# The rounded copy and remainder of a finished attention head, one step later for three heads of four

## The edit

For all but the last head of a turn, the rounded copy on ScalarE and the remainder on GpSimd are issued in step `u == 4` in place of `u == 3`. For the last head of a turn they stay in `u == 3`. They are still the last thing that ScalarE and GpSimd do in their step.

```diff
+def split_now(c):
+
+    j, u = finished(c)
+    return j if j is not None and u == (4 if j < HB - 1 else 3) else None
...
@@ gpsimd, step()
-                if u == 3:
-                    x_lo(it, out_head)
+                if split_now(c) is not None:
+                    x_lo(it, split_now(c))
@@ scalar, step()
-                if finished(c)[1] == 3:
-                    x_hi(it, finished(c)[0])
+                if split_now(c) is not None:
+                    x_hi(it, split_now(c))
```

## What the kernel has to compute

```python
# q, k, v: (2, 8, 768, 64); centroids: (8, 16, 64)
q_assign = np.argmax(np.einsum('bhsd,hcd->bhsc', q_n, c_n), axis=-1)
k_assign = np.argmax(np.einsum('bhsd,hcd->bhsc', k_n, c_n), axis=-1)
mask = q_assign[:, :, :, None] == k_assign[:, :, None, :]
scores = np.where(mask, scale * np.matmul(q, k.transpose(0, 1, 3, 2)), -1e9)
attn = np.exp(scores - np.max(scores, axis=-1, keepdims=True))
attn = attn / (np.sum(attn, axis=-1, keepdims=True) + 1e-09)
attn_out = np.matmul(attn, v)                      # (2, 8, 768, 64)
x = attn_out.transpose(0, 2, 1, 3).reshape(1536, 512)
x = ((x @ w1) * (x @ w2) @ w3) @ w_out             # 512 -> 1024 -> 1024 -> 512
h = x @ w_in                                       # 512 -> 2048
g = np.maximum(h, 0.0) + alpha * np.minimum(h, 0.0)
out = g @ w_out2                                   # 2048 -> 512
```

## Where the time went without the edit

| | |
|---|---|
| time, median of 3 runs | 823.55 us (822.79 to 825.05) |
| time of the profiled execution | 824.03 us |
| its span | 822.2 us |
| TensorE (PE) busy | 769.5 us (94%) |
| VectorE (DVE) busy | 427.3 us (52%) |
| ScalarE (ACT) busy | 337.7 us (41%) |
| GpSimd (POOL) busy | 187.8 us (23%) |
| mean granted TensorE clock | 0.988 of full |
| steps of the attention | from about 83 to about 330 us of the span |

### One profiled run, no edit

The page is one execution under the profiler, slowest core; times in us unless marked ns, Lnnn a source line. Parts: engine busy times, 40 slices in busy tenths (PEclk is TensorE's granted clock), DMA queues, the critical chain, the costliest instruction groups (busy, mean ns, idle before and its releaser), DMA issues.

```text
span 822.2 us, 12330 instructions
## 1 busy us (share of the span) xinstructions
PE 769.5 (94%) x4290; PEld 713.6 (87%) x4290; DVE 427.3 (52%) x704; ACT 337.7 (41%) x679; POOL 187.8 (23%) x210
## 2 busy tenths in 40 slices
PE   5999989888998988859999999999999999999998
PEld 4878978787887978759999999999999999999997
DVE  5233978688887987543221213447544444444442
ACT  5224968678786878442211213343112111112111
POOL 2210464857658567320000000000000000000000
PEclk9999999999999999979999999999999999999999
DMA  8835265472654421511000000334001001001001
GB/s 275 155 119 119 73 130 116 97 153 68 144 123 88 116 68 30 132 52 52 1 1 1 0 0 25 104 102 129 1 1 39 0 1 39 0 0 38 1 1 38
DMA packets 62292, 54.07 MB, mean 66 GB/s; under 512 B 31008, under 2 KB 49456, under 8 KB 62256
## 3 DMA queue, kind: packets, MB, share of 16 engines
q1 hardware_dynamic: 62256, 53.58, 26.3%
HBM read 31.50 MB, written 3.19 MB: 42 GB/s over the span
## 4 chain that ended last, share of the span: by engine, by line
PE 65%; POOL 15%; DMA 6%; DVE 5%; issue 3%; SPq 3%; ACT 2%; POOLq 1%; ACTq 0%; DVEq 0%
PE slot L564 53%; PE acc L564 11%; DMA xo<-xf 4%; POOL xf L511 4%; POOL xf L507 3%; DVE pl L1109 2%; POOL xl L517 1%; POOL oh L486 1%; DVE nm L1103 1%; PE slot L627 1%; PE slot L678 1%; POOL v L460 1%; POOL c L478 1%; ACT ph L885 1%; POOL c L479 1%
## 5 line engine op out<-in xcount | busy, mean ns | idle before, releaser
L564 PE MATMUL slot<-xh,w 128*128 128x384 f32 (+1 forms) x1024 | 276.3, 336 | 0.0
L564 PEld LDWEIGHTS slot<-xh,w 128*128 128x128 f32 x1024 | 186.7, 188 | 2.3
L564 PE MATMUL slot<-xl,w 128*128 (+1 forms) x512 | 172.3, 336 | 0.0
L1003 ACT CAST gh<-gf 128x384 fp32r<-128x384 f32 x64 | 32.9, 514 | 204.2 <-PE acc L564 178.2
L1109 DVE TENSOR_TENSOR pl<-slot,ph 128x384 fp32r<-128x384 f32 x192 | 97.4, 548 | 29.0 <-ACT ph L885 28.8
L627 PE MATMUL slot<-ident,pf 128*128 128x128 f32 x576 | 86.0, 281 | 27.1 <-DVE pl L1109 26.9
L627 PEld LDWEIGHTS slot<-ident,pf 128*128 128x128 f32 x576 | 66.0, 142 | 44.9 <-DVE pl L1109 41.9
L1103 DVE TENSOR_REDUCE nm<-slot 128x1 f32<-128x768 f32 x96 | 90.8, 946 | 21.4 <-PE slot L564 21.0
L564 PEld LDWEIGHTS slot<-xl,w 128*128 128x128 f32 x512 | 96.0, 188 | 2.3
L877 ACT ACTIVATE pf<-slot,nm 128x768 f32<-128x768 f32 x96 | 87.8, 914 | 16.1 <-DVE nm L1103 16.0
L885 ACT CAST ph<-slot 128x384 fp32r<-128x384 f32 x192 | 84.3, 486 | 13.2 <-PE slot L627 11.9
(11 more groups left out here) (121 smaller groups left out, 1116.7 us busy)
## 6 DMA issues: line engine op xcount, KB each, us to landing
stage<-in_moe_w SPq DMA_DIRECT2D x16, 256.0 KB, 3.1
stage<-in_moe_w_in SPq DMA_DIRECT2D x16, 256.0 KB, 2.8
stage<-in_moe_w_out SPq DMA_DIRECT2D x16, 256.0 KB, 3.0
qk<-in_q SPq DMA_DIRECT2D x16, 192.0 KB, 4.0
qk<-in_k SPq DMA_DIRECT2D x16, 192.0 KB, 4.4
vn<-in_v SPq DMA_DIRECT2D x16, 192.0 KB, 2.5
stage<-in_moe_w SPq DMA_DIRECT2D x6, 512.0 KB, 5.7
q<-k SPq DMA_DIRECT2D x16, 192.0 KB, 3.1
```

Of the source, the lines that this page charges most:

```text
L564: return nc.tensor.matmul(o, a, b, start=start, stop=stop)
L1003: copy(gh[j % 2][:, :], gf[j % 2][:, :]).then_inc(gh_done, 1)
```

## Timing with the edit

The kernel now needs 0.61% less time.

The changed kernel takes 817.25 us (median of 8 runs, 813.86 to 821.12); the kernel before takes 822.38 us in the 8 runs beside it. The ratio is 0.9939, with a 95% interval of 0.9913 to 0.9965: faster by 0.6%, 5.1 us. Timed again later, it takes 816.79 us (median of 9) against 823.46 us (17 runs of the kernel before beside them), 6.7 us, with a ratio of 0.9920 (0.9892 to 0.9948); one more execution of each kernel, of 2,659 and 1,934 us, is left out of this comparison and of those with the same runs of the kernel before. In these later runs the mean granted clock is 0.985 for both kernels, so the clock is not what makes the gain small.

A forecast was written before the change was run, and what follows sets the result against it. TensorE was taken as the busiest engine in attention, its pace broken by a side chain through SyncE's transfer, GpSimd and ScalarE's rounded copy. Sum: 823.55 - 12 = about 811.5 us, range 804 to 819.

The forecast's parts named there:

- the wait at the rounded copy: Attention stage: ScalarE idles 39.8 us over 14 heads for GpSimd's normalised head; some 20 us of it can go.
- the last head would not change: Attention stage: the longest ScalarE wait, 12.1 us, must be the very last head's, which is not moved.
- 0.6 of this, 12 us: TensorE in the attention stage: 0.6 of some 20 us of removable ScalarE waiting is gained, so 12 us.
- nearly all: Upper guide for TensorE's share of ScalarE's removed waiting in attention: 26.9 us of 27.7 us.
- about half: Lower guide for TensorE's share, from a single attention head: 1.34 us late of a 2.56 us ScalarE wait.
- The term for what comes back: Attention stage: new waits set against the 12 us gain; the sum, 823.55 - 12, holds none.
- GpSimd does the same work in the same stretch: GpSimd in attention: its 1.84 us remainder comes behind the picks' first part for one head per pair, total work unchanged.
- the next fold hardly moves: GpSimd's fold of the next attention head: claimed to stay nearly in place, with no time put on it.
- the way to a slower kernel: Attention: wait returns one step later at the odd head; remainder delays masks 7 times 0.6 us; about 828 us, chance 0.05.

## Looking back

### Why the prediction was wrong

The forecast was 12 us, and the kernel gained 5.1 us (817.25 against 822.38 us): the right direction and a time inside the range of 804 to 819 us, but less than half of the forecast gain (timed again later, it was 6.7 us).

- **That the wait at the rounded copy held up TensorE, and that the last head would not change: right.** ScalarE's waits for GpSimd's normalised head fell from 39.8 us (14) to 19.3 us (5), where 20 us had been forecast to go; 11.9 us of what is left is the very last head's, and the unmoved fourth heads kept 1.9 us each.
- **That TensorE's idle time would fall by 0.6 of this, 12 us: right at the moved heads.** There it fell by 12.8 us in the traces (14.3 to 1.5). The factor itself was a choice between "nearly all" (26.9 of 27.7 us) and "about half" (1.34 of 2.56 us), and the first of these compares unlike things, since the 26.9 us hold 4.1 us of waits at the picks and 2.6 us at the first feed-forward weight; that 0.6 came out is in part luck.
- **That the sum may take off the 12 us and put nothing against them: wrong, and this is the step that failed.** The term for what comes back was left at nothing, on the ground that GpSimd does the same work in the same stretch. Measured, TensorE's idle time fell by 5.8 us in all, 26.9 to 21.1 us. Of the rest, 6.1 us were given back in two places. VectorE now waits for GpSimd at the last transpose of the picks, 6 times and 7.7 us in all, where it had not waited outside the set-up; TensorE's waits behind the picks rose by 4.7 us. And in the last turn a wait of 2.63 us became 4.03 us, because head 1's copy and remainder fell into the step where the first feed-forward weight is split; about half of these 1.4 us is VectorE's subtraction of that weight, slower beside GpSimd's remainder (with almost no remainder the wait is 3.33 us).
- **That GpSimd does the same work in the same stretch, so that the next fold hardly moves: true, and the wrong comfort.** In the first pair of heads the next fold comes 16.1 us behind the one before it, where it was 16.6 us. The steps had become shorter around the same GpSimd work, so the engine that had been waited for at the copy was now waited for at the picks. The prediction named something near this as the way to a slower kernel (the steps run ahead of GpSimd, and the wait returns at the odd head's copy), with the wrong meeting and a price taken from the delayed remainder instead of the freed time; at 0.05 it was thought unlikely, and nothing of it went into the sum.

The main cause of the measured gain is that ScalarE no longer stands still for the normalised head, and the main cause of its small size is that GpSimd's chain (transfer, fold, normalise, split of v, two parts of the picks, remainder) ends only just ahead of the places where the other engines need it, so that steps made shorter run into it. With the remainder cut to 8 of 384 columns, 1.6 us less per head on GpSimd, the changed kernel takes 806.8 us in place of 817.3 us, and VectorE's instructions are no shorter for it. With the remainder only moved behind the picks, VectorE's wait vanishes, waits of 9.5 us in all for a free `xf` buffer come, and the kernel takes 820.9 us. With the even heads alone moved, nothing is won (822.4 us): the waits at the picks come (7.0 us), and a lower granted clock took up to 2.9 us more (an estimate from means of 0.9805 and 0.9840). With the picks' last transpose one step later, its wait vanishes and the unmoved fourth head waits up to 3.8 us in place of 1.9: 815.8 us.

The granted clock of TensorE is the rival for the missing gain. Over the later runs its mean is 0.985 for the kernel before and for the changed one, so it does not explain why 5 to 7 us came in place of 12. It does blur the variants. With head 1 alone moved, TensorE's waits fell by 7.2 us in the trace and the time by 2.4 us only (820.9 against 823.3 us), with 10.2 us of its trace lost to a low clock against 1.7 us before (an estimate from stretches of 2 us).

The largest single thing left lay in what the change did not touch. With the fourth head of the first three turns moved as well (and the last turn left as it was) the kernel takes 811.3 us, 6.1 us less than the same kernel without it (817.4 us). With the picks' transpose later besides it is 810.1 us, and with the last turn moved too 808.7 us, the fastest complete version, 1.7% under the kernel before (ratio 0.9827, 0.9798 to 0.9857). These three cannot be told apart.

What stays open is how much of the 6.1 us from the fourth head is waits and how much is clock. TensorE's three waits of 5.2 us in all went, but its idle time before the transposes fell by 3.8 us only (20.1 to 16.3 us), because the wait behind the copy of the last turn's first head, which kept its old step, grew from 0.7 to 1.9 us. The mean granted clock over the runs rose from 0.986 to 0.991, worth up to 4.3 us (an estimate: 0.005 of 811 us). The two were not separated.

### What to carry to other kernels

When a stall for a side engine is moved out of the way, ask at once which other engine meets that side engine next in program order; the freed time is spent there until all meetings have slack, or the side engine has less to do. Price the gain from the idle time of the bounding engine at the places you remove, and subtract what the next meeting takes back; look for it by listing every wait on the side engine that is now short or absent but has little slack. Look at the cases that a change leaves out: here the one head in four at its old step was worth 6.1 us, about as much as the whole change. And put the granted clock of each trace beside its waits before a missing gain is laid to another wait.

### What the runs showed of the hardware

**Short waits and TensorE's clock.** In the changed kernel TensorE waited 1.41 us at 222.51 and 1.61 us at 226.88, and then ran at the lower level of its clock. The stretches are of this kernel's trace:

```profile
224.00:226.00 2.00, 1.26 (x8) 0.93 (x6) 0.00 (x0) 1.08 (x2) 1.76 (x3) 1.00 0.24 55
226.00:228.00 2.00, 1.09 (x7) 0.69 (x8) 1.74 (x4) 1.98 (x6) 1.80 (x2) 1.00 0.10 16
228.00:230.00 2.00, 2.00 (x9) 2.00 (x10) 2.00 (x4) 2.00 (x7) 1.23 (x3) 0.58 0.28 84
230.00:232.00 2.00, 2.00 (x11) 1.91 (x10) 1.09 (x2) 0.84 (x4) 1.20 (x4) 0.57 0.34 72
232.00:234.00 2.00, 2.00 (x15) 1.97 (x14) 1.73 (x5) 1.99 (x5) 0.00 (x0) 1.00 0.83 216
```

At 229.58 four score matmuls take 1.49 us, and at 232.97 they take 0.86 us. The same two waits (1.41 us at 221.71, 1.62 us at 226.08) in the repeat of the same kernel had no low stretch behind them, so it is a matter of the single execution. Nor need two waits stand close together. With no head of the last turn moved, a single wait of 1.65 us (256.42), with none of over 0.5 us in the 29 us before it, has a granted clock of 0.75, 0.50 and 0.90 over 256 to 262 us behind it; a wait of 2.35 us in the kernel before (113.84) has none. The kernel's 8 runs show the spread: the slowest, 821.12 us, had a mean clock of 0.977, and the fastest, 813.86 us, had 0.989. The Trainium skill, page "TensorE: Matmul & The Clock Gate", section "Part 1: The HAM clock gate (the "warmup" mystery)", describes a gate with two levels set by recent activity, whose phase varies from run to run; the traces agree (whole stretches show 0.50 or 1.00, as 324 to 326 us and 232 to 234 us of the changed kernel's trace, and the two traces of one kernel differ).

**VectorE beside GpSimd.** The subtraction of a 128x1024 weight with two SBUF inputs took 1.93 us while GpSimd wrote a remainder (318.53 to 320.34), and 1.23 us in the kernel where that remainder had ended first. In the kernel with the short remainder it took 1.22 us in the same step. Which of the two starts first matters. When GpSimd's instruction was already running, VectorE's subtraction grew by about 0.8 of the time that both ran: 0.70 us for 0.85 us, and in the same trace 0.54 us for 0.68 us and 0.83 us for 0.98 us (1.77 us at 329.92, 2.06 us at 332.71). When the subtraction had started first, it kept its 1.23 us, and GpSimd's fold grew, from 1.84 to 2.35 us for 0.69 us together (at 325.46 in the repeat of the changed kernel). The Trainium skill, page "GPSIMD Engine Reference", section "1. Specifications", says that the two engines share SBUF interfaces, with contention for VectorE instructions with two SBUF inputs; the trace agrees, with 0.7 us for this one. VectorE's subtraction of the probabilities, which has one of its two inputs in PSUM, took 549 ns in the changed kernel and with almost no remainder on GpSimd alike.
